# Moving the first loads and the first mixing chunk of an attention, expert and mixing kernel

## The chip, the cores and the metric

The kernel runs on one core of one Trainium2 chip, as one launch. The metric is the time on the device in microseconds (us), the median of three runs. The engines are TensorE (PE, with its weight loads as PEld), VectorE (DVE), ScalarE (ACT), GpSimd (POOL) and SyncE (SP). Each of them runs its own list of instructions in order, and they wait for one another through semaphores.

## What is computed

Three stages follow one another, all in float32, with 2 batches, 768 tokens and 512 features (8 heads of 64).

```python
# attention: key j is kept for query i if 0 <= i - j < 96, or j < 8
scores = q @ k.T / 8 - slope[h] * dist;  a = softmax(scores over kept keys);  x = a @ v
# experts: 8 of them, one per token (its own argmax, or the one of the token before)
out[s] = p[e] * (relu(x[s] @ w1[e]) @ w2[e])
# mixing of each token with the one before it (x is now the experts' output)
x_prev = concatenate([zeros, x[:, :-1]])
xk = mu_k * x + (1 - mu_k) * x_prev;   xr = mu_r * x + (1 - mu_r) * x_prev
k = relu(xk @ w_k);  v = (k * k) @ w_v;  r = sigmoid(xr @ w_r);  result = r * v
```

## The kernel before

**Attention.** Work goes by pairs of heads (4 pairs, `HP`), and in each pair by 12 slots: 2 batches times 6 tiles of 128 queries. For each slot TensorE makes the scores of two heads against a window of keys, DVE adds the bias and finds the maximum, ACT takes the exponential, TensorE turns the probabilities (L1462), DVE copies them out (L1047), and TensorE multiplies them with the values (L1475, L1476, `values(g)`). Scores run three slots ahead of the values. The queries and keys of one batch are turned by `turn_qk` (L1415, four pieces of three tiles) and copied by ACT (`set_qk_t`, L759 to L765). For batch 1 of a pair those four turns are put among the slots, from slot 2 on.

The loads are issued by SP on one DMA queue (q1 in the profile), in the order of its program: for batch 0 four loads of queries and keys (L513), then six loads of values (L519 to L523), then the same for batch 1. One load of queries or keys is 128 x 6 rows of 256 bytes, so 768 packets for data; the six value loads of a batch make 2 x (768 + 480 + 160) = 2816. All four query and key loads of a batch count on one semaphore (`qk_in`), and the first turn waits for all four. The six value loads count on `v_got`, for which `values` waits once per batch. ACT issues two small loads of parameters (L750, L752) on its own queue (q10) at the start, and after its first copies a 768 KB fill of zeros (L769). While it waits for the first keys, TensorE runs `warm_up` (L1405): 5 times 8 transposes of the identity, and 2 times 8 more after the first four turns.

**Experts.** The tokens are sorted into tiles of 128, one expert each; a tile is 24 matmuls of 512 columns for each of its two layers. Every float32 operand is split in two parts, `hi` and `lo`, and a product is three matmuls (`three`, L1610 to L1612). ACT and DVE split the next weights meanwhile. At the end of a tile ACT writes the scaled result (`y_out`, L890) and POOL stores it to `y_tokens`.

**Mixing.** Four chunks of 384 tokens (`CT`), each with 4 blocks of features (`DK`). The weights are the stationary operand for `k` (L1610 to L1612, `bank_a<-x_hi,w_hi` and so on): 8 output blocks (`FK`) times 4 feature blocks times 3 matmuls, 96 matmuls of 384 columns. ACT applies relu (L945), POOL squares (L739), ACT and DVE split the square (L948, L1362). Then come 36 matmuls for `r` and 72 for `v` of 512 columns each.

**The first chunk** is special, since its newest rows may still be in the last expert tile. SP loads its rows as far as stored (`y_first`); TensorE turns them into four banks of PSUM (L1736); ACT copies these to `y_t` (L958); TensorE multiplies `y_out` with a one-hot matrix `last_pick` into four other banks (L1743), which gives the rows of the last tile in their places; DVE adds the two (L1339). Then the mixing runs for n = 0 to 7 (4 feature blocks for `xk`, 4 for `xr`): ACT scales the row before (`prev`, L919), DVE adds the row itself (`mix_one`, L1326), ACT rounds to `x_hi` (L926), DVE takes `x_lo` (L1343). TensorE's matmuls of block d wait for `mix_lo_set` of d, but only for the first output block f = 0; f alternates between two banks, and f = 2 waits for ACT's relu of f = 0, which ACT's program has behind its whole mixing.

## Time and profile before

| | us |
|---|---|
| median of 3 runs | 535.08 (534.84 to 535.63) |
| the profiled execution, its own time | 535.96 |
| its span, first to last instruction | 534.3 |
| PE busy in the span | 510.2 (95%) |
| DVE busy | 331.9 (62%) |
| ACT busy | 258.9 (48%) |
| POOL busy | 147.0 (28%) |

The chain that ended last lies on PE for 89% of the span, on DVE for 5%, on SP's queue for 2% and on DMA, ACT and issue for 1% each. So what counts is where TensorE waits, and where its clock is low. The attention fills about 13 to 130 us, the routing 130 to 154, the experts 154 to 350.5, and the four mixing chunks the rest. A line such as L1610 is a line of the kernel before; a bracket behind a row is the idle time of its engine ahead of it, and what ended it.

### The profile page before, as it was taken

The numbers are of one execution on the slowest core, as the hardware profiler recorded it, in microseconds if no ns is written. First come the engines' busy times: TensorE is split into PE (matmuls) and PEld (weight loads), VectorE is DVE, ScalarE is ACT, GpSimd is POOL, SyncE is SP. The second block draws the span as 40 slices with busy tenths as digits, with TensorE's granted clock in tenths as the row PEclk, the third lists the DMA queues.
The fourth block names the chain that finished last, engine by engine and source line by source line (L and its number), as shares of the span: only waits on it lengthen the run. The fifth ranks groups of instructions, "written<-read, shape, count | busy, mean of one in ns | idle before, by whom it ended". The sixth has DMA issues, their size and how long they took to land.

```text
span 534.3 us, 9124 instructions
## 1 busy us (share of the span) xinstructions
PE 510.2 (95%) x2900; PEld 430.4 (81%) x2901; DVE 331.9 (62%) x644; ACT 258.9 (48%) x548; POOL 147.0 (28%) x197
## 2 busy tenths in 40 slices
PE   8699999998599999999999999979999999999997
PEld 7587888885478888888888888859889889988985
DVE  3378777775757156547392984755468459549691
ACT  3475767663026254738273865566362352443410
POOL 7047000712023222222222232303152243323400
PEclk9799999999589999999999999999999999999999
DMA  9967557693018239375665794211002001100101
GB/s 161 265 172 173 118 116 174 202 340 122 1 61 295 99 98 309 127 270 174 219 230 182 253 399 175 80 59 61 0 1 98 20 0 51 66 0 1 61 0 59
DMA packets 71859, 70.72 MB, mean 132 GB/s; under 512 B 51008, under 2 KB 51024, under 8 KB 71824
## 3 DMA queue, kind: packets, MB, share of 16 engines
q1 hardware_dynamic: 66016, 54.80, 34.2%
q0 software_dynamic: 3824, 12.35, 6.5%
q10 hardware_dynamic: 1984, 3.15, 1.8%
q8 instruction: 16, 0.26, 0.2%
q14 instruction: 19, 0.16, 0.1%
HBM read 58.74 MB, written 11.54 MB: 132 GB/s over the span
## 4 chain that ended last, share of the span: by engine, by line
PE 89%; DVE 5%; SPq 2%; DMA 1%; issue 1%; ACT 1%; DVEq 0%; ACTq 0%
PE bank_a L1610 10%; PE bank_a L1612 10%; PE bank_a L1611 10%; PE bank_c L1610 8%; PE bank_c L1612 8%; PE bank_c L1611 8%; PE bank_b L1612 4%; PE bank_b L1611 4%; PE bank_b L1610 4%; PE bank_b L1462 4%; PE bank_c L1476 4%; PE bank_c L1475 3%; PE bank_b L1653 3%; PE bank_t L1452 3%; PE bank_t L1415 2%; PE bank_a L1452 2%
## 5 line engine op out<-in xcount | busy, mean ns | idle before, releaser
L1261 DVE TENSOR_TENSOR w_lo<-mix_w,w_hi 128x1024 fp32r<-128x1024 f32 x64 | 74.7, 1218 | 0.0
L854 ACT ACTIVATE w_hi<-mix_w 128x1024 fp32r<-128x1024 f32 x64 | 64.2, 1057 | 12.9 <-issue 12.9
L774 ACT ACTIVATE region<-region,neg_max 128x256 f32<-128x256 f32 (+1 forms) x96 | 46.3, 483 | 34.9 <-DVE neg_max L1023 34.9
L1610 PE MATMUL bank_c<-w_hi,hid_hi 128*128 128x512 f32 x128 | 52.8, 412 | 0.0
L1610 PE MATMUL bank_a<-w_hi,xe_hi 128*128 128x512 f32 x128 | 51.4, 402 | 0.5 <-DVE xe_lo L1265 0.5
L1047 DVE COPY region<-bank_b 128x512 f32<-128x512 f32 (+1 forms) x48 | 30.9, 644 | 32.3 <-PE bank_b L1462 30.4
L1612 PE MATMUL bank_a<-w_hi,xe_lo 128*128 128x512 f32 x128 | 50.0, 391 | 0.0
L1612 PE MATMUL bank_c<-w_hi,hid_lo 128*128 128x512 f32 x128 | 50.0, 391 | 0.0
L1611 PE MATMUL bank_a<-w_lo,xe_hi 128*128 128x512 f32 x128 | 49.9, 390 | 0.0
L1611 PE MATMUL bank_c<-w_lo,hid_hi 128*128 128x512 f32 x128 | 49.8, 389 | 0.0
L1610 PE MATMUL bank_a<-x_hi,w_hi 128*128 128x384 f32 x128 | 44.4, 347 | 3.1 <-DVE x_lo L1343 3.0
L707 POOL DMA_INDIRECT y_tokens<-region,row_out x17 | 25.1, 1475 | 73.4 <-ACT region L890 72.5
L1280 DVE TENSOR_TENSOR hid_lo<-bank_b,hid_hi 128x512 fp32r<-128x512 f32 x32 | 22.1, 691 | 36.4 <-ACT hid_hi L879 18.3
L1611 PE MATMUL bank_a<-x_lo,w_hi 128*128 128x384 f32 x128 | 43.9, 343 | 0.0
L1612 PE MATMUL bank_a<-x_hi,w_lo 128*128 128x384 f32 x128 | 43.8, 342 | 0.0
L739 POOL TENSOR_TENSOR region<-region 128x384 f32<-128x384 f32 x32 | 27.4, 858 | 59.0 <-ACT region L945 53.4
L1373 DVE RECIPROCAL region<-region 128x512 f32<-128x512 f32 x12 | 40.2, 3353 | 0.4
L945 ACT ACTIVATE region<-bank_a 128x384 f32<-128x384 f32 x32 | 15.7, 490 | 49.3 <-PE bank_a L1612 49.2
L1293 DVE TENSOR_SCALAR x_tok<-bank_a 128x512 f32<-128x512 f32 x16 | 11.1, 691 | 41.8 <-PE bank_a L1612 41.6
L732 POOL TENSOR_TENSOR x_lo<-region,x_hi 128x384 fp32r<-128x384 f32 x24 | 24.1, 1026 | 43.7 <-ACT x_hi L926 43.7
L1476 PE MATMUL bank_c<-region 128*128 128x64 f32 x192 | 35.4, 273 | 0.0
L1362 DVE TENSOR_TENSOR kk_lo<-region,kk_hi 128x384 fp32r<-128x384 f32 x32 | 24.1, 777 | 15.1 <-ACT kk_hi L948 15.0
(296 smaller groups left out, 1216.1 us busy)
## 6 DMA issues: line engine op xcount, KB each, us to landing
mix_w<-in_moe_w SPq DMA_DIRECT2D x64, 512.0 KB, 5.7
region<-in_q SPq DMA_DIRECT2D x16, 192.0 KB, 3.7
region<-in_k SPq DMA_DIRECT2D x16, 192.0 KB, 4.0
region<-in_v SPq DMA_DIRECT2D x16, 192.0 KB, 2.8
x_rows<-x_tok POOLq DMA_DIRECT2D x4, 768.0 KB, 5.4
out<-region SPq DMA_DIRECT2D x12, 256.0 KB, 2.1
region<-y_tokens ACTq DMA_DIRECT2D x9, 256.0 KB, 2.8
mix_w<-in_moe_w_k SPq DMA_DIRECT2D x4, 512.0 KB, 6.6
```

The costliest lines, as they stand in the source:

```text
L707: pool.indirect_dma_start(out=y_tokens, out_offset=bass.IndirectOffsetOnAxis(ap=row_out[:, 0:1].bitcast(U32), axis=0), in_=y_out, in_offse ...
L739: nc.gpsimd.tensor_tensor(out=kk[:, f % 4, :], in0=relu[:, f % 2, :], in1=relu[:, f % 2, :], op=ALU.mult).then_inc(k_sq, 1)
L774: nc.scalar.activation(src, src, ACT.Exp, bias=neg_max[:, c:c + 1], scale=-1.0, accum_out=row_sum[:, c:c + 1]).then_inc(probs_ready, 1)
L854: nc.scalar.activation(w_hi[s][:, piece(n)], raw[:, piece(n)], ACT.Copy).then_inc(w_hi_split, 1)
L1047: nc.vector.tensor_copy(prob_t_w[:, g % 2, 0:cols], prob_bank[:, 0:cols]).then_inc(probs_t_set, 1)
L1261: tt(w_lo[s][:, piece(n)], raw[:, piece(n)], w_hi[s][:, piece(n)], ALU.subtract).then_inc(w_split[n], 1)
L1373: nc.vector.reciprocal(gate_r[:, m, :], gate_r[:, m, :]).then_inc(r_gate, 1)
L1452: last = mm(score_bank(g, hh)[:, 0:win_cols(i)], q_t[d, b, i * P:(i + 1) * P], k_w[d, b, keys], start=True, stop=True)
L1476: last = mm(pv_bank(hh, i), prob_t_w[:, g % 2, own:own + P], v_in[:, b, i, d], start=i == 0, stop=True)
L1610: mm(out, lhs[0], rhs[0], start=first, stop=False)
L1611: mm(out, lhs[0], rhs[1], start=False, stop=False)
L1612: return mm(out, lhs[1], rhs[0], start=False, stop=last)
```

## The change

Four things are changed.

**Loads.** SP's program now has three of the four query and key loads of batch 0, then the four of batch 1, then the values of both. The fourth (the keys of the second head) is issued by ACT, behind its two parameter loads. The two warm-ups are 3 and 1 groups of 8 instead of 5 and 2.

**Distances.** DVE computes the distances of the windowed case ahead of the branch, mixed with the steps that decide on it; ACT waits for them (`near_set`) inside the branch.

**First chunk, rows.** The turned rows (now matmuls in transpose mode with `start` on the first and no `stop`) and the one-hot product are accumulated in the same bank, `y_bank(d)`, so the copies L958 and the adds L1339 go. ACT's `prev` and DVE's `mix_one` read that bank directly, for all n. Since `prev` reads 383 columns and writes behind column 0, `mix_tmp`'s column 0 is cleared instead of `y_t`'s. The last expert rows `y_out` are written in two halves of 256 columns, in every tile. Four copies of one column (`y_t[:, d, CT]`) are added after the mixing. Two matmuls of 512 columns (`keep_busy`) stand between the products and the first `k` matmul.

**First chunk, keys.** Here four output blocks (`AHEAD`) run together, each in a bank of its own (`k_bank`): for each feature block d, the 12 matmuls of f = 0 to 3, then f = 4 to 7 as before. ACT's loads of the next chunk's rows move from f = 2 to f = 6, its split of `w_r` from ahead of relu to behind the split of the square, and DVE's part of it one f earlier.

The core of the diff:

```diff
+        def y_bank(d):
+            return (bank_t[:, 0, :], bank_b[:, 0, :], bank_c[:, 1, :], bank_c[:, 0, :])[d][:, 0:CT]
+        AHEAD = 4
+        def k_bank(first, f):
+            return (bank_a[:, 0, :], bank_a[:, 1, :], bank_t[:, 1, :], bank_b[:, 1, :])[f if first and f < AHEAD else f % 2][:, 0:CT]
...
+            load_head(sp, q_in, q_tok, 0, 0, 0)
+            load_head(sp, k_in, k_tok, 0, 0, 0)
+            load_head(sp, q_in, q_tok, 0, 0, 1)
+            load_qk(0, 1)
             for b in range(B):
-                load_qk(0, b)
                 load_v(0, b)
...
+            load_head(act, k_in, k_tok, 0, 0, 1)
...
-                    nc.scalar.activation(y_out, bank_c[:, 0, :], ACT.Copy, scale=gains[:, bass.ds(t, 1)]).then_inc(y_out_set, 1)
+                    for half in range(2):
+                        cols = slice(half * Y_HALF, (half + 1) * Y_HALF)
+                        nc.scalar.activation(y_out[:, cols], bank_c[:, 0, cols], ACT.Copy, scale=gains[:, bass.ds(t, 1)]).then_inc(y_out_set, 1)
...
+                    share = mu_rest[:, n // DK, n % DK:n % DK + 1]
+                    if first:
+                        act.wait_ge(last_added, min(n + 1, DK))
+                        nc.scalar.activation(mix_tmp[:, n % 2, 1:CT], y_bank(n % DK)[:, 0:CT - 1], ACT.Copy, scale=share).then_inc(prev_part, 1)
...
                 for n in range(2 * DK):
-                    mix_one(0, n)
-                    if n + 2 < DK:
-                        add_last(n + 2)
-                        dve.wait_ge(y_t_set, n + 2)
+                    mix_one(0, n, y_bank(n % DK))
                     if n >= 1:
                         lo(n - 1)
...
-            warm_up(bank_b[:, 0, :], 5)
+            warm_up(bank_b[:, 0, :], 3)
...
+                if first:
+                    for d in range(DK):
+                        pe.wait_ge(w_split[d], E + 1)
+                        pe.wait_ge(mix_lo_set, d + 1)
+                        for f in range(AHEAD):
+                            last = k_part(f, d)
+                            if d == DK - 1:
+                                last.then_inc(k_done, 1)
+                for f in range(AHEAD if first else 0, FK):
                     if f >= 2:
-                        pe.wait_ge(k_relu, c * FK + f - 1)
+                        pe.wait_ge(k_relu, c * FK + (f - 3 if first and f < AHEAD + 2 else f - 1))
...
+                def add_last(d):
+                    mm(y_bank(d), y_out[:, d * P:(d + 1) * P], last_pick[:, :], start=False, stop=True).then_inc(last_added, 1)
+                turn(0)
+                turn(1)
                 pe.wait_ge(last_pick_set, 1)
+                pe.wait_ge(y_out_set, tiles * 2 + 1)
+                add_last(0)
+                turn(2)
+                add_last(1)
+                pe.wait_ge(y_out_set, tiles * 2 + 2)
+                turn(3)
+                add_last(2)
+                add_last(3)
                 pe.sem_inc(y_turned, CH)
+                keep_busy(2, bank_b[:, 1, :])
```

The order of the instructions shows it at three places. First SP's queue at the start of the program, before and then after; `mix_w` is here the memory that also holds shifted values.

```order
L513 DMA region<-in_q 128x6x64
L513 DMA region<-in_k 128x6x64
L513 DMA region<-in_q 128x6x64
L513 DMA region<-in_k 128x6x64
L519 DMA region<-in_v 128x6x64
L521 DMA mix_w<-in_v 96x5x64
L523 DMA mix_w<-in_v 32x5x64
```

```order
L402 DMA region<-in_q 128x6x64
L402 DMA region<-in_k 128x6x64
L402 DMA region<-in_q 128x6x64 x2
L402 DMA region<-in_k 128x6x64
L402 DMA region<-in_q 128x6x64
L402 DMA region<-in_k 128x6x64
L525 DMA region<-in_v 128x6x64
```

The values of batch 0 stood behind four loads of 768 packets, and stand now behind seven; the loads of batch 1 stood behind them. Next ACT's queue at the start of the program, after the change.

```order
L759 DMA params<-in_n_global 128x2
L761 DMA params<-in_n_local 128x2
L402 DMA region<-in_k 128x6x64
L769 ACT_TABLE_LOAD
L769 ACTIVATE region<-bank_t 128x384 [waits qk_turned]
```

The row of L402 is new there; the other four stood in a row before. Last TensorE's queue from the turn of the first chunk's rows into its first `k` matmuls, before and then after (`region` is `y_out` or a mixed operand, `x_tok` holds `y_first`).

```order
L1736 MATMUL bank_t<-ident,x_tok 128x128 [waits x_lo_set]
L1736 MATMUL bank_t<-ident,x_tok 128x128 x5
L1736 MATMUL bank_b<-ident,x_tok 128x128 x6
L1743 MATMUL bank_c<-last_pick,region 128x384 [waits y_out_set,last_pick_set]
L1743 MATMUL bank_c<-last_pick,region 128x384
L1743 MATMUL bank_a<-last_pick,region 128x384
L1743 MATMUL bank_t<-last_pick,region 128x384 [waits first_set]
L1748 UNCONDITIONAL_BRANCH
L1704 ISA [waits w_split0]
L1610 MATMUL bank_a<-x_hi,w_hi_52 128x384 [waits mix_lo_set]
```

```order
L1753 MATMUL bank_t<-last_pick,region 128x384 [waits y_out_set]
L1749 MATMUL bank_c<-ident,x_tok 128x128 x3
L1753 MATMUL bank_b<-last_pick,region 128x384
L1762 REGISTER_ALU
L1749 MATMUL bank_c<-ident,x_tok 128x128 [waits y_out_set]
L1749 MATMUL bank_c<-ident,x_tok 128x128 x2
L1753 MATMUL bank_c<-last_pick,region 128x384 x2
L1618 MATMUL bank_b<-w_hi_52 128x512 [waits w_split0]
L1618 MATMUL bank_b<-w_hi_52 128x512
L1609 MATMUL bank_a<-x_hi,w_hi_52 128x384 [waits mix_lo_set,w_split0]
```

Only six of the twelve turns now stand ahead of the first product, and the other two groups of three stand between the products.

## Rows read from the trace of the kernel before

**Rows 1.** Busy time by stretch: us, busy and count by engine, clock, DMA share, GB/s
```profile
0.00:13.30 13.30, 10.79 (x80) 9.55 (x81) 4.63 (x24) 5.21 (x14) 9.63 (x41) 1.00 0.92 161
...
17.50:21.50 4.00, 3.99 (x17) 3.02 (x18) 1.10 (x5) 2.07 (x6) 0.00 (x0) 0.50 1.27 214
...
154.10:350.50 196.40, 196.35 (x960) 163.04 (x961) 115.53 (x131) 107.23 (x143) 51.32 (x66) 1.00 0.59 203
...
356.70:377.00 20.30, 19.34 (x97) 17.88 (x98) 14.50 (x21) 13.17 (x26) 6.21 (x7) 0.92 0.12 40
```

**Rows 2.** Timeline, first 22 us: start, us, engine, line, operation, idle before
```profile
1.74 5.88 PE L1405 MATMUL bank_b<-ident 128*128 128x128 f32 x40 [1.74 <-POOL ident L604]
...
7.83 0.55 PE L1415 MATMUL bank_t<-ident,region 128*128 128x128 f32 x3 [0.21 <-DMA region<-in_k]
...
12.57 0.70 PE L1452 MATMUL bank_a<-region 64*128 64x256 f32 x4 [0.33 <-DVE neg_max L1023]
...
17.51 0.87 PE L1415 MATMUL bank_t<-ident,region 128*128 128x128 f32 x3 [4.23 <-DMA region<-in_k]
...
21.44 0.60 PE L1476 MATMUL bank_c<-region 128*128 128x64 f32 x4
```

**Rows 3.** Chain of waits, first 22 us: start, us, what
```profile
10.29 7.08 DMA region<-in_k
```

**Rows 4.** DMA queues, 2 to 5.2 us: packets, MB, share of the engines
```profile
q1 hardware_dynamic: 1730, 0.44, 59.8%
q10 hardware_dynamic: 268, 0.00, 4.0%
```

**Rows 5.** DMA queues, 5.4 to 6.6 us
```profile
q1 hardware_dynamic: 1226, 0.31, 113.5%
```

**Rows 6.** DMA queues, 13 to 15 us
```profile
q10 hardware_dynamic: 298, 0.61, 85.9%
q1 hardware_dynamic: 226, 0.06, 19.7%
```

**Rows 7.** TensorE by stretch: us, busy and count, granted clock, DMA share, GB/s
```profile
14.80:15.00 0.20, 0.00 (x0) 0.50 1.11 417
...
134.40:151.00 16.60, 10.96 (x92) 0.50 0.06 17
```

**Rows 8.** Timeline around the first mixing chunk
```profile
350.89 0.69 ACT L890 ACTIVATE region<-bank_c,gains 128x512 f32<-128x512 f32 x1 [3.87 <-PE bank_c L1612]
...
351.84 1.46 PE L1743 MATMUL bank_c<-last_pick,region 128*128 128x384 f32 x4
...
353.42 1.19 ACT L919 ACTIVATE region<-region,mu_rest 128x384 f32<-128x384 f32 x2 [0.31 <-DVE region L1339]
...
356.75 0.45 PE L1610 MATMUL bank_a<-x_hi,w_hi 128*128 128x384 f32 x1 [2.17 <-DVE x_lo L1343]
...
376.96 0.39 PE L1610 MATMUL bank_b<-wr_hi,x_hi 128*128 128x512 f32 x1
```

**Rows 9.** Chain of waits, first chunk: start, us, what
```profile
355.68 0.55 DVE region L1339
...
358.61 0.48 DVE x_lo L1343
...
359.80 0.48 DVE x_lo L1343
...
362.29 0.32 PE bank_a L1612
...
363.49 0.17 PE bank_a L1611
```

**Rows 10.** Timeline of ScalarE and GpSimd inside the first chunk
```profile
368.83 0.49 ACT L945 ACTIVATE region<-bank_a 128x384 f32<-128x384 f32 x1 [0.23 <-PE bank_a L1612]
...
369.63 1.05 ACT L937 ACTIVATE wr_hi<-mix_w 128x1024 fp32r<-128x1024 f32 x1
...
369.40 0.83 POOL L739 TENSOR_TENSOR region<-region 128x384 f32<-128x384 f32 x1 [1.25 <-ACT region L945]
```

More of the change, by code:

```diff
@@ L931, in chunk @@
                 for f in range(FK + 1):
+                    if f == (6 if first else 2) and not last:
+                        act.wait_ge(y_turned, c * CH + CH)
+                        chunk_in(c + 1)
+                    if f < FK:
+                        act.wait_ge(k_done, c * FK + f + 1)
+                        if f >= 2:
+                            act.wait_ge(k_sq, c * FK + f - 1)
+                        nc.scalar.activation(relu[:, f % 2, :], k_bank(first, f), ACT.Relu).then_inc(k_relu, 1)
+                    if f >= 1:
+                        act.wait_ge(k_sq, c * FK + f)
+                        nc.scalar.activation(kk_hi[:, f - 1, :], kk[:, (f - 1) % 4, :], ACT.Copy).then_inc(k_hi_set, 1)
                     if first and 3 <= f < 3 + WR_PIECES:
@@ L953, in chunk @@
                     chunk_mix(c + 1, False)
-            for d in range(DK):
-                act.wait_ge(first_turned, d + 1)
-                nc.scalar.activation(y_t[:, d, 1:CT + 1], first_rows_bank(d)[:, 0:CT], ACT.Copy).then_inc(first_set, 1)
             chunk_mix(0, True)
@@ L1614, in _, with keep_busy @@
             warm_up(bank_t[:, 1, :], 2)
[L1616 removed]
+            def keep_busy(times, bank=bank_t[:, 1, :]):
                 for n in range(times):
[L1619 removed]
+                    mm(bank, w_hi[0][:, 0:P], w_hi[0][:, 0:512], start=True, stop=True)
             pe.wait_ge(spread_set, 2)
@@ L1695, in turn_chunk, with chunk, k_part @@
                     last.then_inc(y_turned, 1)
-            def chunk(c, last_chunk):
-                for f in range(FK):
+            def chunk(c, first, last_chunk):
+                def k_part(f, d):
+                    return three(k_bank(first, f), [wk_cols(w, d, f) for w in (w_hi[0], w_lo[0])],
+                                 [x[:, d, :] for x in (x_hi, x_lo)], d == 0, d == DK - 1)
+                if first:
+                    for d in range(DK):
+                        pe.wait_ge(w_split[d], E + 1)
[5 more added lines that the diff above has]
+                for f in range(AHEAD if first else 0, FK):
                     if f >= 2:
-                        pe.wait_ge(k_relu, c * FK + f - 1)
+                        pe.wait_ge(k_relu, c * FK + (f - 3 if first and f < AHEAD + 2 else f - 1))
                     for d in range(DK):
                         if f == 0:
-                            pe.wait_ge(w_split[d], E + 1)
                             pe.wait_ge(mix_lo_set, c * 2 * DK + d + 1)
-                        last = three(bank_a[:, f % 2, 0:CT], [wk_cols(w, d, f) for w in (w_hi[0], w_lo[0])],
-                                     [x[:, d, :] for x in (x_hi, x_lo)], d == 0, d == DK - 1)
+                        last = k_part(f, d)
                     last.then_inc(k_done, 1)
                 pe.wait_ge(mix_lo_set, c * 2 * DK + 2 * DK)
+                if first:
+                    pe.wait_ge(y_t_set, DK)
                 pe.wait_ge(wr_lo_set, WR_PIECES)
@@ L1733, in first_chunk, with turn @@
                 pe.wait_ge(x_lo_set, tiles + 1)
-                for d in range(DK):
+                def turn(d):
                     for m in range(CH):
-                        last = nc.tensor.transpose(first_rows_bank(d)[:, m * P:(m + 1) * P], y_first[:, m, d * P:(d + 1) * P], ident[:, :])
-                    last.then_inc(first_turned, 1)
-                pe.wait_ge(last_pick_set, 1)
-                pe.wait_ge(y_out_set, tiles + 1)
-                for d in range(DK):
-                    if d == DK - 1:
-                        pe.wait_ge(first_set, 1)
-                    last = mm(last_rows_bank(d)[:, 0:CT], y_out[:, d * P:(d + 1) * P], last_pick[:, :], start=True, stop=True)
-                    last.then_inc(last_added, 1)
+                        nc.tensor.matmul(y_bank(d)[:, m * P:(m + 1) * P], y_first[:, m, d * P:(d + 1) * P], ident[:, :],
+                                         is_transpose=True, start=m == 0, stop=False)
+                def add_last(d):
+                    mm(y_bank(d), y_out[:, d * P:(d + 1) * P], last_pick[:, :], start=False, stop=True).then_inc(last_added, 1)
+                turn(0)
+                turn(1)
+                pe.wait_ge(last_pick_set, 1)
+                pe.wait_ge(y_out_set, tiles * 2 + 1)
[6 more added lines that the diff above has]
+                add_last(3)
                 pe.sem_inc(y_turned, CH)
+                pe.wait_ge(w_split[0], E + 1)
+                keep_busy(2, bank_b[:, 1, :])
             first_chunk()
-            with pe.Fori(0, CHUNKS - 1) as c:
-                chunk(c, False)
-            chunk(CHUNKS - 1, True)
+            chunk(0, True, False)
+            with pe.Fori(1, CHUNKS - 1) as c:
+                chunk(c, False, False)
+            chunk(CHUNKS - 1, False, True)
 _INS = ['q', 'k', 'v', 'n_global', 'n_local', 'moe_w_gate', 'moe_w_local', 'moe_w1', 'moe_w2',
```

104 lines of the change are left out of this document (39 added, 65 removed).

## The prediction

> **What bounds the kernel now.** I read the busy time by stretch first. In the expert stage TensorE is busy for 196.35 of 196.40 us at full clock [rows 1], so an edit that only touches ACT, DVE or POOL there costs and gives nothing. That leaves the places where TensorE stands or is slow. The timeline shows two. At 17.51 it has stood for 4.23 us for the last key load of batch 1 [rows 2]; after that stall the granted clock is 0.50, the lower of its two levels (1.2 of 2.4 GHz), up to 21.5 [rows 1, 7]. The second is the first mixing chunk: 96 `k` matmuls start at 356.75, 2.17 us late, and `r` follows at 376.96 [rows 8]. That is 20.2 us. The chain of waits says why: at first TensorE gets a block only each 359.80 - 358.61 = 1.19 us, from DVE's `x_lo`, and later matmuls stand 0.32 apart where they stand 0.17 apart at full clock [rows 9]. The change works on exactly these two places.
>
> **Start: the loads.** At 13.27 (12.57 + 0.70) TensorE has the scores of slot 2 and needs the first turn of batch 1; it gets it at 17.51 [rows 2], since its last key load, issued at 10.29, lands 7.08 later, at 17.4 [rows 3]. Ahead of it and with it lie 3072 + 2816 + 3072 = 8960 data packets. In the new order the batch 1 keys lie within the first 6144 packets and the values of batch 0 come last of the same 8960. The queue moved 1226 packets in 1.2 us once alone [rows 5], 1020 a us, so 6144 are through near 10 us and the turn at 13.3 finds its data. What is late next is `values(0)` with its wait on `v_got`: the same 8960 packets, with the same 768 KB fill among them, so I take the same landing, 17.4. Behind `values(0)` TensorE holds the scores of slot 4, for which DVE and ACT wait. By work alone, `values(0)` came 21.44 - 17.51 = 3.93 us after the turn, at half clock. A part of that is ACT and DVE, which the clock does not touch; between 1.97 (all of it halved) and 3.93 I take 3.3, nearer the row. So work allows 16.6 and the load 17.4. Against 21.44 that is a gain of 3.9 (to 17.5, with 0.1 for the handover), and no less of it is kept later: from there on every load of the attention is released by a count of work that comes earlier too.
>
> **Start: what eats into it.** The fourth load of batch 0 moves to ACT's queue q10, behind the parameters. From 2 to 5.2 us q10 moved 268 packets, and q1 1730 [rows 4]: 540 a us, about half of what q1 moves alone [rows 5]. So the keys of head 1 can start at 5.3. The first turn stands at 7.83, released by this load [rows 2]; 3072 packets at these rates (1730 by 5.2, the other 1342 at 1020) are through at 6.5, so landing takes 1.3 more. The new order can't beat 7.8, as the same packets are ahead in sum. If both queues ran on in the slow mode, 540 + 84 = 624 a us shared evenly, 784 packets (768 and 16 for the semaphore) would need 2.5 us, to 7.8, and land at 9.1. I take 8.2, near the fast end, because the slow mode ended with the small packets. A delay of 0.4 is hidden under the wait for the values (16.6 against 17.4).
>
> The clock may not be hidden. The first warm-up is 40 matmuls in 5.88 us, to 7.62 [rows 2]; 24 of them end near 5.2, and TensorE then stands for 3 us. After 13.27 it stood too, and at 14.8 the clock was at 0.50 [rows 7]. If it falls here, the 12 turns and 8 warm-ups, 20 x 0.12 = 2.3 us, take twice that, and ACT's copies behind them end about 1.3 us later (the last warm-ups are not waited for). Then `values(0)` is at 16.6 + 0.4 + 1.3 = 18.3, a gain of 3.1. I put even chances on this. Term A is the middle between 3.9 and 3.1, rounded up for a landing of the values before 17.4: 3.6. Its ends: 4.8 (the values land early, 21.44 - 16.6), and 1.6 (first turn 1.3 later, 1.3 for the clock, 3.93 for the work: 13.27 + 1.3 + 1.3 + 3.93 = 19.8).
>
> TensorE did nothing but transposes in its first 9 us, and its granted clock was 1.00 throughout [rows 1]. The Trainium skill ("TensorE: Matmul & The Clock Gate", Part 4: PE-mode transpose) says that transposes do not count as PE-busy in the same way; by that rule fewer of them change nothing and the start would give 3.9. The trace, which holds the clock on transposes alone, does not agree.
>
> **Distances.** DVE's steps move ahead of the branch, and ACT's first bias then waits for its own copies and DMA issue instead. 0, hidden by ACT's copies; at most 0.2 either way, inside A's ends.
>
> **First chunk: its start.** `y_out` starts at 350.89 and takes 0.69 [rows 8]. Half of it I put at 0.42, so the first product starts at 351.45 instead of about 351.8. Eight records of the products, 4 of them in 1.46 us [rows 8], give 0.65 for one product and 0.15 to drain it: done at 352.3. ACT's `prev` starts there and not at 353.42 [rows 8], where it stood behind the copies and DVE's add. A second add of 0.55 stood on DVE at 355.68, right ahead of the `x_lo` that releases TensorE [rows 9]; it goes too, but ACT's `prev(1)` waits for the second product and the three turns ahead of it. Step by step: `prev(0)` 352.4 to 352.9, `prev(1)` 353.3 to 353.8, `x_hi` to 354.4, `x_lo` to 355.2. The `k` matmuls start at 355.3 instead of 356.75, 1.4 us earlier. Reading PSUM instead of SBUF I price at 0 (between -0.1 and +0.1 an instruction, 16 of them). The two `keep_busy` end by 355.2, under that wait.
>
> **First chunk: its length.** A block now brings 12 matmuls, 12 x 0.174 = 2.1 us, against the 1.19 between two blocks [rows 9]. So TensorE no longer waits for mixing: 96 x 0.174 = 16.7 us. What could be late next is ACT. It is free of the mixing near 362.4 (1.4 earlier), and then gives per f a relu of 0.49 and a split of about as much, POOL a square of 0.83, and twice 1.05 for `w_r` [rows 10]. Laid out, relu of f = 4, which f = 6 on TensorE waits for, ends at 368.1; TensorE comes there at 355.3 + 72 x 0.174 = 367.8. Cost 0.4. `w_r` is split by 370.9, before `r`. So `k` ends at 355.3 + 16.7 + 0.4 = 372.4 against 376.96. Term B is 4.5; it has three parts, 1.4 start, 1.4 waits and 1.7 clock (3.4 us at half clock, of which half is lost). Ends: 5.1 without ACT's wait and with a start 0.2 sooner; 2.3 if the clock falls again (1.7) and ACT holds TensorE 0.9 instead of 0.4.
>
> **The rest.** `y_out` in halves costs ACT some 0.15 in each tile; TensorE waits for it only a layer later, so 0, and 17 x 0.15 = 2.5 if that cover were gone. From 130 to 154 us TensorE is sparse and its clock was 0.50 for 16.6 us [rows 7]; when it rises again depends on when work meets it, so a shift by 4 us may give or take up to 1. I take 0.
>
> **Sum.** 3.6 + 4.5 = 8.1. The profiled execution took 535.96 (span 534.3 and 1.66 around it), so it would take 527.9. It lies 0.88 above the median, 535.08, from which I subtract the same: 527.0.
>
> **Rivals.**
> *The start gives little.* The values land no earlier than before and the clock is down, so A is its lower end 1.6: 529.0. For it: the idle at 5.2, and q10's slow packets. Against it: the packet count.
> *Both give more.* The values land before they are needed, the clock holds, ACT never holds TensorE: A 4.6, B 5.0, 525.5. The handover from one wait to the next speaks against both at once.
> *The first chunk turns ACT-bound.* If relu, split and square run one behind the other for f = 4 to 7, or the clock falls, B is 2.3: 529.2. For it: ACT has three kinds of work there. Against it: its sum for a block, about 1 us, is under TensorE's 2.1.
> *The moved key load makes it slower.* From 13 to 15 us q10 moved 298 packets while q1, with work queued, moved 226 [rows 6]. But if the load goes at q10's own early rate, 268 in 3.2 us, 784 packets need 9.3 us from 5.3: 14.6, landed at 15.9, first turn 8.0 later. Then `values(0)` is at 13.27 + 8.0 + 3.93 = 25.2, with 1.9 for the clock 27.1, A is -5.7, and the time 535.08 + 5.7 - 4.5 = 536.3. It decides from a first turn at 15.7 on; a turn between 14 and 15.6 gives no change. What speaks against it is that the early packets were of 8 bytes, and the load's are of 256.
> The Trainium skill ("DMA: Bandwidth & Descriptors", Queues, rings and completion order) says that each DMA engine takes turns between its queues. By that the load gets at least its half of 1020 a us, is through at 6.8 and lands at 8.1. With 298 to 226 packets the trace roughly agrees.
>
> **Chances.** Forecast 0.57 (own range 526.0 to 528.3); start gives little 0.19; both more 0.12; ACT-bound 0.06; slower 0.03; no change 0.03. A change of under 0.2% (1.1 us) can't be told from none. So faster 0.94, same 0.03, slower 0.03. The range takes in the two rivals near it and not the sum of their worst: 525.2 to 530.2.
>
> **What would show it.** First turn at 7.8 to 9, batch 1's turn at 13.3 to 15 without a wait for keys, `values(0)` released by a DMA of values near 17.5; `k` matmuls from 355.3 - 3.6 = 351.7 on, 17.1 us until `r`, at clock 1.00, with one short wait for ACT's relu. The forecast is wrong if the first turn waits for the key load past 9, if the clock is at 0.50 inside the `k` matmuls, or if experts or routing change in length by over 1 us.

## The result and the profile after

The changed kernel takes 527.37 us in the median of 4 runs (525.79 to 530.09), the kernel before 535.36 (534.84 to 537.35) beside it: a ratio of 0.985, 95% interval 0.983 to 0.988. It is faster by 8.0 us; 527.0 was predicted. The profiled execution was the slowest of the four, 530.09 (span 528.4), so against the 535.96 of before the two traces differ by 5.9 only. A ratio compares a kernel with the kernel before that ran in the same series. Medians and ratios leave out slow executions, those more than 1.5% above the fastest of the same kernel (below, two of one_bank and one of key_on_sp).

Busy time by stretch, the stretches of [rows 1] moved with the work (us, busy and count of PE, PEld, DVE, ACT, POOL, granted clock, DMA share, GB/s):

```profile
0.00:13.30 13.30, 8.45 (x56) 7.57 (x57) 3.85 (x23) 4.83 (x12) 9.58 (x41) 1.00 0.93 157
13.30:18.10 4.80, 2.72 (x21) 1.64 (x17) 2.76 (x12) 4.13 (x16) 0.00 (x0) 1.00 1.18 296
19.00:26.50 7.50, 7.50 (x38) 6.47 (x34) 2.48 (x9) 2.31 (x8) 0.49 (x1) 0.54 1.17 275
153.30:349.50 196.20, 196.20 (x960) 162.82 (x961) 115.52 (x130) 109.46 (x158) 52.01 (x66) 1.00 0.58 203
354.40:371.10 16.70, 16.70 (x98) 16.70 (x98) 14.43 (x24) 13.15 (x27) 6.75 (x7) 1.00 0.11 34
```

The experts are as long as before (196.2), and the first chunk's `k` matmuls take 16.7 us with no gap at clock 1.00, where [rows 1] had 20.3 at 0.92. The row to stop at is the third: TensorE is busy all the time, but with 38 matmuls in 7.5 us at clock 0.54.

The timeline of TensorE at the start, against [rows 2]:

```profile
1.74 4.77 PE L1404 MATMUL bank_b<-ident 128*128 128x128 f32 x24 [1.74 <-POOL ident L613]
8.22 0.55 PE L1414 MATMUL bank_t<-ident,region 128*128 128x128 f32 x3 [1.71 <-DMA region<-in_k]
12.95 0.70 PE L1451 MATMUL bank_a<-region 64*128 64x256 f32 x4 [0.33 <-DVE neg_max L1037]
18.04 0.43 PE L1475 MATMUL bank_c<-region 128*128 128x64 f32 x2 [2.05 <-DMA mix_w<-in_v]
```

The first turn comes at 8.22. The 4.23 us of waiting for keys at 17.51 are gone; batch 1's turn is at 13.58 and waits for no load. The wait is now in front of `values(0)`: 2.05 us, for the shifted values. The chain of waits has that load where [rows 3] had the keys:

```profile
11.89 6.11 DMA mix_w<-in_v
```

and the queues from 13 to 15 us show what shares the engines with it, as in [rows 6]:

```profile
q10 hardware_dynamic: 216, 0.44, 65.5%
q1 hardware_dynamic: 561, 0.14, 51.5%
```

q10 is the fill of zeros; it takes the larger share of the engines.

The timeline around the first chunk, against [rows 8 to 10]:

```profile
350.08 0.84 ACT L903 ACTIVATE region<-bank_c,gains 128x256 f32<-128x256 f32 x2 [3.89 <-PE bank_c L1611]
...
350.60 0.91 PE L1753 MATMUL bank_t<-last_pick,region 128*128 128x384 f32 x2
...
351.62 0.58 ACT L933 ACTIVATE region<-bank_t,mu_rest 128x383 f32<-128x383 f32 x1 [0.70 <-PE bank_t L1753]
...
353.68 0.55 DVE L1347 TENSOR_TENSOR x_lo<-region,x_hi 128x384 fp32r<-128x384 f32 x1
...
354.42 0.37 PE L1609 MATMUL bank_a<-x_hi,w_hi 128*128 128x384 f32 x1
```

```profile
366.22 0.47 ACT L954 ACTIVATE region<-bank_a 128x384 f32<-128x384 f32 x1
```

```profile
371.09 0.40 PE L1609 MATMUL bank_b<-wr_hi,x_hi 128*128 128x512 f32 x1
```

From the last expert's last group of matmuls (350.30 before, 349.48 after) to the first `k` matmul it was 6.45 us and is 4.94; from there to `r` 20.21 and 16.67. ACT's relu of f = 4 is done at 366.69, and TensorE would need it at 354.42 + 72 x 0.174 = 366.95: it arrives 0.3 ahead, not 0.3 late.

How far the changed kernel is ahead, place by place, in the two traces:

| | before | after | ahead |
|---|---|---|---|
| `values(0)` | 21.44 | 18.04 | 3.4 |
| DVE starts to divide the first block of rows (its reciprocal) | 29.29 | 29.55 | -0.3 |
| the same for the 16th and last block | 122.89 | 121.28 | 1.6 |
| first expert matmul | 154.15 | 153.24 | 0.9 |
| last expert's last matmuls | 350.30 | 349.48 | 0.8 |
| first `k` matmul | 356.75 | 354.42 | 2.3 |
| `r` | 376.96 | 371.09 | 5.9 |

So the chunk gives 5.05, and the start, which is 3.4 ahead at 18 us, keeps 0.8 in this execution. That is the question of the experiments: what takes 2.6 us of the start's gain, and whether it always does. Of these, 0.7 is lost between the last block and the first expert matmul (1.6 to 0.9); no run looks into that part, and it stays open.

### The profile page after: what moved, and what is told of

The parts are those of the page before. It is cut to its first block, busy times and chain, and to the rows that moved or that the text cites. A ratio compares the mean times of both kernels' runs of the same rounds, so it can differ in the third digit from the quotient of the medians.

```text
span 528.4 us, 9095 instructions
## 1 busy us (share of the span) xinstructions
PE 507.0 (96%) x2878; PEld 428.6 (81%) x2879; DVE 328.8 (62%) x644; ACT 259.3 (49%) x560; POOL 148.5 (28%) x197
## 4 chain that ended last, share of the span: by engine, by line
PE 91%; DVE 3%; SPq 2%; DMA 2%; issue 1%; ACT 0%; DVEq 0%; ACTq 0%; POOLq 0%
PE bank_a L1609 10%; PE bank_a L1611 10%; PE bank_a L1610 10%; PE bank_c L1609 8%; PE bank_c L1611 8%; PE bank_c L1610 8%; PE bank_b L1611 4%; PE bank_b L1609 4%; PE bank_b L1610 4%; PE bank_c L1475 4%; PE bank_b L1461 4%; PE bank_c L1474 3%; PE bank_b L1652 3%; PE bank_t L1451 3%; PE bank_a L1451 2%; PE bank_t L1414 2%
## 5 line engine op out<-in xcount | busy, mean ns | idle before, releaser
L1609 PE MATMUL bank_a<-x_hi,w_hi 128*128 128x384 f32 x120 | 40.6, 338 | 0.0
L1610 PE MATMUL bank_a<-x_lo,w_hi 128*128 128x384 f32 x120 | 40.6, 338 | 0.0
L1611 PE MATMUL bank_a<-x_hi,w_lo 128*128 128x384 f32 x120 | 40.5, 338 | 0.0
L954 ACT ACTIVATE region<-bank_a 128x384 f32<-128x384 f32 x30 | 14.7, 491 | 45.7 <-PE bank_a L1611 44.8
L1475 PEld LDWEIGHTS bank_c<-region 128*128 128x128 f32 x192 | 29.2, 196 | 2.3 <-DMA mix_w<-in_v 2.3
```

Of the source, the lines that this page charges most:

```text
L1475: last = mm(pv_bank(hh, i), prob_t_w[:, g % 2, own:own + P], v_in[:, b, i, d], start=i == 0, stop=True)
L1609: mm(out, lhs[0], rhs[0], start=first, stop=False)
L1610: mm(out, lhs[0], rhs[1], start=False, stop=False)
L1611: return mm(out, lhs[1], rhs[0], start=False, stop=last)
```

## Experiments

**One part alone.** First the changed kernel once more, then with the loads and warm-ups as before, then the kernel before with only loads and warm-ups changed, then the changed kernel with its fill of zeros later.

> The changed kernel once more, beside the others on the same chip. Its four times so far lie at 525.8, 525.9, 528.8 and 530.1 us, and the traced one is the slowest. Theory one (clock at the start): the slow ones are those in which the granted clock falls to 0.50 after the wait for batch 0's values at 18 us; then times fall again into two groups 2 to 4 us apart, and a profile with a time near 526 shows clock 1.00 from 18 to 25 us. Rival (a chip's difference): all times here lie within 1 us of one another, at one level.

```diff
 chunk_only: the changed kernel, with
-            load_head(sp, q_in, q_tok, 0, 0, 0) ... load_qk(0, 1) ... load_head(act, k_in, ...)
+            for b in range(B):
+                load_qk(0, b)
+                load_v(0, b)
+            warm_up(bank_b[:, 0, :], 5) ... warm_up(bank_c[:, 1, :], 2)
 loads_only: the kernel before, with the opposite edit
 fill_late: the changed kernel, with
-            fill_zeros()                    (ACT)
+            sp.wait_ge(consts_pool, 6)      (SP, behind the last load of values)
+            sp.dma_start(y_tokens[1:1 + CT, :]..., zeros...).then_inc(zero_filled, 16)
```

> Loads and warm-ups as in the kernel before, the rest as changed: the first chunk's part alone. From the two traces the stretch from the last expert matmul to the first r matmul shrank from 26.7 to 21.6 us. Theory one (the gains are independent): 5.05 less than the kernel before, 530.0 to 530.6, and that stretch again at 21.6. Rival (the start's gain is what shifts the clock or collisions of later stages, so the parts don't add): 528.5 or less, or over 532.

> The kernel before with the new load order, the key load on ACT's queue and the shorter warm-ups only. Theory one: the last expert matmul ends 0.8 to 4 us earlier than before, according to whether the clock falls at 18 us, so 531.2 to 534.5; values(0) is released by a value load near 18.0, and the first turn of batch 1 at 13.6 waits for no load. Rival (the loads give nothing, their whole gain is eaten): 535 or more.

> The changed kernel with the 768 KB fill of zeros issued by SP at the end of the attention instead of by ACT at 10.6 us. In the changed kernel q10 moved 393 of the fill's packets between 13 and 17 us, while batch 0's values were due. Theory one (the fill delays the values, the idle costs clock): the values land 1 to 2 us earlier, near 16.5, TensorE idles under 1 us before values(0), the clock holds at 1.00 through 25 us, and the kernel takes 524.5 to 525.5. Rival (the packets of 256 bytes alone set the landing): values(0) stays at 17.8 to 18.1 and the time equals the changed kernel's.

Measured, beside a kernel before of 536.49 (533.67 to 537.50; the ratios are not those of the medians, which are up to 0.003 lower). The columns behind the ratio are places in the one trace of each kernel, as in the table above; "again" is after_again:

| | median (from to) | ratio, 95% | `values(0)` | first block | last block | last experts | `k` to `r` |
|---|---|---|---|---|---|---|---|
| again | 529.61 (528.42 to 531.88) | 0.990, 0.986 to 0.994 | 17.93 | 25.63 | 120.30 | 347.98 | 16.99 |
| chunk_only | 530.84 (526.40 to 532.36) | 0.990, 0.983 to 0.996 | 21.59 | 31.09 | 122.31 | 349.92 | 16.69 |
| loads_only | 534.54 (531.30 to 537.61) | 0.999, 0.996 to 1.001 | 17.91 | 25.61 | 117.62 | 345.65 | 20.20 |
| fill_late | 526.00 (525.11 to 527.33) | 0.983, 0.979 to 0.987 | 16.76 | 24.43 | 116.58 | 344.59 | 16.68 |

The chunk's gain is the same with the old loads (5.65 in the medians, 5.05 by places), and the loads alone leave the chunk at 20.20. chunk_only keeps the distances, the halves of `y_out` and `keep_busy`; no run takes these back one by one, so their share is not shown.

The start's gain is another matter. loads_only gives 2.0 in the median, and the interval of its ratio holds 1.000, although its trace is 5.3 ahead at the last block; on top of the chunk the start gives 530.84 - 529.61 = 1.2 in the medians of this series and nothing in the ratios (0.990 both). And the same changed kernel is 3.9 us earlier at the first block in its second trace. The start's gain depends on something that varies from run to run. The times of "again" fit neither of its two theories: they are no two groups and not within 1 us, and an execution of 528.90 had the clock at 1.00 where the theory expected that of one near 526.

The late fill, expected at 524.5 to 525.5, is 3.6 below "again" in the medians; the intervals of their ratios overlap only at their ends. In the traces 1.2 of it is there at `values(0)` (17.93 to 16.76) and at the first block; the rest comes behind it.

**The clock.** The busy time by stretch of "again" in the same 7.5 us:

```profile
19.00:26.50 7.50, 7.05 (x60) 5.87 (x57) 4.67 (x18) 4.41 (x16) 0.00 (x0) 1.00 1.16 265
```

60 matmuls at clock 1.00 against 38 at 0.54, after an idle of 1.85 us in place of 2.05. So the wait for the values is not only late work: in some executions the clock is at 0.50 after it. Of the 3.9 us at the first block 0.6 is something else, an add of VectorE that took 0.77 us in place of 0.17 (below); 3.3 go with the clock. At the last expert matmuls the two traces are only 1.5 apart (349.48 and 347.98). A test fills that idle with 16 transposes into a free bank.

```diff
+                    if g == LAG_PV:
+                        for n in range(16):
+                            nc.tensor.transpose(bank_c[:, 1, 0:P], ident[:, :], ident[:, :])
                     if g >= LAG_PV:
                         values(g - LAG_PV)
```

> The changed kernel with 16 transposes of the identity into a free bank on TensorE ahead of the first values matmul, where it idles for about 2 us (16.0 to 18.0). One of the two traces of the changed kernel has the clock at 0.50 from about 19 to 26.5 us and its first division on DVE at 29.55; the other has 1.00 and 25.63. Theory (the idle makes the clock fall): with the idle filled, values(0) is still at 17.9 to 18.1, the clock stays 1.00 up to 28 us and the first division is at 25.5 to 26. Rival (the clock falls for another reason, or the fill work delays the values by more than it saves): clock 0.50 in 19 to 26 us, or values(0) past 18.5. The time lies near the faster runs of the changed kernel either way, since the collision of DVE with GpSimd stays.

The timeline and the busy time of that kernel:

```profile
15.72 1.91 PE L1545 MATMUL bank_c<-ident 128*128 128x128 f32 x16
17.83 0.66 PE L1475 MATMUL bank_c<-region 128*128 128x64 f32 x4 [0.20 <-DMA mix_w<-in_v]
```

```profile
12.00:19.00 7.00, 6.44 (x50) 4.55 (x46) 3.70 (x20) 4.98 (x19) 0.00 (x0) 1.00 1.20 258
19.00:26.50 7.50, 7.50 (x63) 6.47 (x62) 4.67 (x18) 4.51 (x16) 0.00 (x0) 1.00 1.01 223
```

The clock held and the first block was reached at 25.53. That is one trace, and the clock also held in four of six traces with the idle left open (below), so it is not shown that the transposes held it. The time is 528.44 (ratio 0.990, 0.984 to 0.996), no better than the changed kernel: its third block was at 41.34, as in "again" (41.35), while loads_only had it at 38.45. A second loss of about 3 us lies between the first block and the third.

**A small add that stretches.** In the traces the add in front of the reciprocal (128 x 6 elements) usually takes 0.17 us and sometimes ten times that. The timeline of the kernel before, VectorE and GpSimd:

```profile
41.73 2.18 DVE L1033 TENSOR_SCALAR row_rec<-row_sum 128x6 f32<-128x6 f32 x1
```

```profile
41.54 2.35 POOL L659 TENSOR_TENSOR w_lo<-mix_w,w_hi 128x1024 fp32r<-128x1024 f32 x1
```

41.73 + 2.18 = 43.91 and 41.54 + 2.35 = 43.89: it ends when GpSimd's instruction ends. It is the same in every trace, wherever the add starts inside one of GpSimd's subtractions or casts (1.04 us). What it costs can be read from all 14 traces: from the first block to the third it takes 11.9 to 13.4 us where the second and third add lose up to 0.7 us together, and 14.7 to 15.8 us where they lose 2.0 to 3.3. I first tried another form of the add, on the kernel before and on fill_late:

```diff
-                ts(row_rec[:, cols], row_sum[:, cols], 1e-9, None, ALU.add).then_inc(dve_chain, 1)
+                stt(out=row_rec[:, cols], in0=row_sum[:, cols], scalar=1e-9, in1=row_sum[:, cols], op0=ALU.mult, op1=ALU.add).then_inc(dve_chain, 1)
```

> The kernel before with one DVE instruction in another form: row_sum + 1e-9 as scalar_tensor_tensor (row_sum * 1e-9 + row_sum) in place of tensor_scalar, 16 times, 128 x 6. In the trace of before this tensor_scalar takes 0.17 us as a rule, but 2.18 and 1.16 us in two blocks, ending each time within 0.1 us of the end of GpSimd's tensor_tensor w_lo. Theory (the form waits for GpSimd's access to the memory, another form does not): all 16 take under 0.3 us, and the kernel is 1.5 to 3.5 us faster than before. Rival (DVE waits for GpSimd whatever the form, or the row only mirrors a wait of another kind): durations over 1 us stay where GpSimd runs, and the time equals before.

> The changed kernel with both: the fill of zeros issued late by SP, and the division's addition as scalar_tensor_tensor. Theory: the start keeps its whole gain, values(0) at 16.8, and no DVE instruction of the attention waits for GpSimd; the last expert matmul starts near 344.0 and the kernel takes 522.5 to 525. Its runs spread less than those of the changed kernel (under 2 us). Rival (the spread and the loss lie in the routing or in the chip): 525 to 528 as with the late fill alone.

535.54 for before_port (ratio 0.998, 0.995 to 1.000) and 525.91 for fill_late_port (0.982, 0.979 to 0.984; fill_late had 0.983): no gain. In before_port's trace three of the adds started well inside one of GpSimd's instructions and took 0.63, 0.47 and 0.48 us; the third add of the kernel before, 2.18 us there, came 0.08 ahead of one here and took 0.16. The timeline of fill_late_port:

```profile
37.12 2.29 DVE L1049 SCALAR_TENSOR_TENSOR row_rec<-row_sum 128x6 f32<-128x6 f32 x1
```

```profile
37.03 2.35 POOL L671 TENSOR_TENSOR w_lo<-mix_w,w_hi 128x1024 fp32r<-128x1024 f32 x1
```

The new form waits too. I took this as "the form does not matter", which was too much: it has two inputs in SBUF. So the last two tests take the add away (`row_sum` is at least 1, 1e-9 is lost in it), and take GpSimd's long operation away (the low part of the first expert's weights is then left out).

```diff
 fill_late_recip: fill_late, with
-                ts(row_rec[:, cols], row_sum[:, cols], 1e-9, None, ALU.add) ...
-                nc.vector.reciprocal(row_rec[:, cols], row_rec[:, cols]) ...
+                nc.vector.reciprocal(row_rec[:, cols], row_sum[:, cols]) ...
 fill_late_quiet: fill_late, with
-                nc.gpsimd.tensor_tensor(out=w_lo[0]..., in0=raw..., in1=w_hi[0]..., op=ALU.subtract) ...
+                nc.gpsimd.tensor_copy(w_lo[0][:, piece(n)], w_hi[0][:, piece(n)]) ...
```

> The changed kernel with the zero fill issued later by SP, and in the attention DVE's small add (row_rec<-row_sum, 128x6) left out: the reciprocal reads row_sum directly. In earlier runs this add stretched from 0.17 to 1.2 to 2.3 us and ended each time with GpSimd's tensor_tensor w_lo; with the add written as another operation it stretched the same way. Theory 1 (what waits for GpSimd is any DVE instruction that only touches SBUF, whatever its form): the reciprocal now takes the stall, at least one of the first three is over 0.5 us and ends with an end of w_lo; time as fill_late, 526 (525 to 527.5). Theory 2 (only the two-operand-speed forms such as this add wait, the reciprocal does not): every reciprocal is 0.19 to 0.2 us, TensorE has no gap at 38 to 44 us, rec2 at most 37.9 and rec15 at 116.6 or before; time 524 to 525.5.

> The changed kernel with the late fill, and GpSimd's four subtractions w_lo of expert 0 (128x1024, 2.36 us each) replaced by copies with one input (about 1.04 us each), so the low part of the first expert's weights is left out. Theory 1 (DVE's small add is held by GpSimd's two-input operation): no row_rec add is over 0.3 us, rec2 at 37.7 or before, clock 1.00 from 28 to 58 us, rec15 at 116.6 or before; time 524.5 to 525.5 against 526.0 for the kernel with the late fill alone. Rival (any GpSimd operation holds it, or something else at this place does): adds of up to 1.04 us beyond 0.17, ending with a copy's end, or of 1.2 to 2.3 as before; time 525.5 to 527.

Beside a kernel before of 535.34: fill_late_recip 525.08 (524.91 to 526.47; ratio 0.982, 0.978 to 0.986), fill_late_quiet 524.95 (524.52 to 525.55; 0.981, 0.977 to 0.985). Beside fill_late's ratio of 0.983 (0.979 to 0.987) that is no difference in time that the intervals can tell. So leaving out the add is not shown to make the kernel faster, and what follows is read from the traces. In fill_late_recip the timeline has a reciprocal that starts inside a GpSimd operation:

```profile
88.06 0.19 DVE L1049 RECIPROCAL row_rec<-row_sum 128x6 f32<-128x6 f32 x1
```

```profile
87.73 1.04 POOL L669 CAST w_hi<-mix_w 128x1024 fp32r<-128x1024 f32 x1 [41.65 <-DMA mix_w<-in_moe_w]
```

and the view of its line has all 16:

```profile
L1049 DVE RECIPROCAL row_rec<-row_sum x16: 180/185/191, 24.0 to 116.1; 128x6 f32<-128x6 f32 x16
```

None waited, though three started clearly inside one of GpSimd's. In fill_late_quiet the add still meets a copy:

```profile
88.42 0.53 DVE L1049 TENSOR_SCALAR row_rec<-row_sum 128x6 f32<-128x6 f32 x1
```

```profile
87.88 1.04 POOL L669 CAST w_hi<-mix_w 128x1024 fp32r<-128x1024 f32 x1 [44.69 <-DMA mix_w<-in_moe_w]
```

88.95 against 88.92: a cast holds the add too, to its own end, so a shorter operation holds it less (at most 0.70 here). Not everything of GpSimd's does: the last add of each trace starts within 0.01 us of a DMA issue by GpSimd (0.76 us) and takes 0.17. Theory 1 of fill_late_recip, that any SBUF-only instruction waits, falls; theory 2 stands, with the third block at 36.89 and the last at 116.13 (fill_late 37.70 and 116.58, fill_late_port 39.44 and 118.32). Theory 1 of fill_late_quiet, that only GpSimd's two-input operation holds the add, falls as well.

The Trainium skill ("SBUF — State Buffer", Who interferes with whom) has a rule for it: VectorE and GpSimd share one pair of ports as an exclusive lock for a whole instruction; `tensor_scalar` can enter a two-port mode, and a VectorE instruction with two inputs in SBUF needs it against a GpSimd instruction that reads SBUF, while one with one input outside those modes doesn't contend. The traces agree with all three: 2.18 us for the `tensor_scalar`, 2.29 for the form with two inputs, 0.19 for the reciprocal. No run here shows the reverse, GpSimd held by VectorE.

**The four banks alone taken back.** In the changed kernel `AHEAD` is 0, so the first chunk mixes block after block in two banks, but still reads its rows from the shared banks.

```diff
-        AHEAD = 4
+        AHEAD = 0
-                        pe.wait_ge(mix_lo_set, d + 1)        (in the loop that is now empty)
```

> The changed kernel with the k matmuls of the first chunk one output block after the other in two banks, as before (no four banks together), all else as changed. From the last expert matmul, the k matmuls start 4.94 later and r 16.67 after that in the changed kernel, against 6.45 and 20.2 before. Theory (the four banks give the waits and the clock back, the shared banks give the start): k starts 4.9 later as changed, but is paced by x_lo, 1.19 a block; k to r lasts 18.5 to 20.2, so the kernel is 2 to 3.5 us slower than the changed one. Rival (the earlier start alone brings the gain, ACT's new order fills in): k to r within 17.5, and the time as changed.

531.47 (529.55 to 536.96) beside 536.08; ratio 0.992, 0.989 to 0.995. From the last experts to `k` 4.92, `k` to `r` 20.07. Busy time by stretch, the chunk and two stretches of the attention:

```profile
357.90:377.90 20.00, 17.71 (x97) 16.43 (x97) 14.99 (x25) 13.28 (x27) 6.54 (x7) 1.00 0.13 40
34.00:40.00 6.00, 4.84 (x34) 4.21 (x34) 4.97 (x19) 2.39 (x10) 2.73 (x3) 0.84 0.98 302
40.00:49.00 9.00, 9.00 (x40) 7.04 (x39) 4.41 (x15) 3.42 (x13) 7.84 (x5) 0.50 0.41 72
```

So the earlier start (1.5) comes with the shared banks, and the four banks give all of the shorter run (3.4 of 20.07), although here no part of it was at half clock. Its first four blocks took 4.07 us for 2.09 us of matmuls (2.0 of waits for mixing; 4.70 in the kernel before, where the clock fell among them), and at 365.36 it waited for a relu, as loads_only did for 1.09:

```profile
365.36 0.45 PE L1609 MATMUL bank_a<-x_hi,w_hi 128*128 128x384 f32 x1 [1.17 <-ACT region L954]
```

The other two rows show what can follow a stretched add. With an add of 1.69 us at 32.83 TensorE is idle for 1.16 of 6 us, waiting for DVE's copy behind it:

```profile
36.08 0.63 PE L1461 MATMUL bank_b<-ident,region 128*128 128x128 f32 x4 [1.16 <-DVE region L1061]
```

Then the clock is at 0.50 for 9 us: 40 matmuls, where "again" does 69. From the third block to the eighth it takes 37.35 us against 32.1. In "again" adds of 1.39 and 1.64 us left 0.86 of the same 6 us idle, and the clock stayed at 1.00. With one trace of each, that the idle made the clock fall is not shown.

**The rest of the start.** Two small parts taken back in the changed kernel: ScalarE's load of keys issued by SP, and the long warm-ups.

```diff
 key_on_sp
-            load_head(act, k_in, k_tok, 0, 0, 1)
+            load_head(sp, k_in, k_tok, 0, 0, 1)      (SP, fourth)
 warm_long
-            warm_up(bank_b[:, 0, :], 3) ... warm_up(bank_c[:, 1, :], 1)
+            warm_up(bank_b[:, 0, :], 5) ... warm_up(bank_c[:, 1, :], 2)
```

> The changed kernel with the fourth load of batch 0 (keys of head 1) issued by SP as its fourth transfer and no longer by ScalarE. Theory (the order of the loads gives the start's gain, the second queue nothing): first turn at 7.8 to 8.3 instead of 8.22, batch 1's turn at 13.3 to 13.9 and values(0) at 17.5 to 18.1; time the changed kernel's within 0.5, 527.4 to 529.6. Rival (the second queue matters, since SP issues one transfer after the other): first turn later by 0.5 to 1 us, values(0) still at 18, as it waits for its own load; time again the same within 0.5. A third way: first turn at 7.3 or before and values(0) by 17.2, then ScalarE's queue cost something, and the time is 0.5 to 1 below the changed kernel's.

> The changed kernel with the warm-ups as long as before (5 and 2 instead of 3 and 1 rows of eight). Theory (the start waits for loads, and the clock was 1.00 in either kernel up to 12 us): first turn 8.1 to 8.7, values(0) at 17.9 to 18.1, time the changed kernel's within 0.7. Rival (the shorter warm-ups are part of the gain, since 40 transposes end only at 7.62 and the last ones stand ahead of the turns): first turn 0.3 to 0.8 later, at 8.6 to 9.0, and batch 1's turn at 14.0 to 14.4; values(0) still near 18, so again the time within 0.7. Whether the first values fall in a half-clock stretch decides 3.9 us of the profiled run in either case: rec0 at 25.6 or at 29.5.

527.09 (525.82 to 528.41; ratio 0.985, 0.980 to 0.989) and 527.94 (526.22 to 530.30; 0.987, 0.982 to 0.991): both as the changed kernel. With the load on SP the first turn came at 7.80, batch 1's at 13.14 and `values(0)` at 17.44, each 0.4 to 0.6 earlier; the second queue gives nothing and costs half a microsecond, which the total does not resolve. With the long warm-ups the first turn was at 8.48 and `values(0)` at 17.92, and this execution lost the clock behind its wait of 1.65 us (0.54 from 19 to 26.5). Its first block, at 30.96, also stands behind an add of 2.35 us. Of seven traces with the new loads and the fill at its old place, one had its idle filled (hold_clock). Of the other six, two fell to 0.50 there, after idles of 2.05 and 1.65 us, and four did not, after 1.57, 1.85, 1.90 and 1.97. So the length of this idle alone does not decide it; what does stays open.

## Why the prediction was right, and where not

**The first turn, the keys.** 8.2 predicted, 8.22 measured; q1 moved 1593 packets and q10 273 in 2 to 5.2 us. Batch 1's turn waits for no load. The packet count of the queue was enough for both. With all keys on SP the first turn came at 7.80, the 7.8 that the prediction gave as the least.

**What is late next.** It was named (`values(0)`, on its load) and put at 17.5; it came at 18.04, 17.93, 17.91, and 17.44 with the keys on SP. The landing was about 0.5 late. The fill was taken over with the old landing, 17.4, at no price of its own: with it out of the way `values(0)` starts at 16.55 to 16.9 in four traces. Work alone was to allow 16.6; in fill_late_recip it allows 16.0 (0.53 of waiting before 16.55).

**The clock.** It was given even chances of falling between the warm-ups and the first turn, since 24 transposes were to end near 5.2 and leave 3 us idle. They took 4.77 us, to 6.51, and left 1.71: from 4 to 6 us TensorE did 12 of them, and 18 in the kernel before, both at a granted clock of 1.00. Why they were slower is open. The clock fell there in 2 of 10 traces with short warm-ups (fill_late and fill_late_quiet, 0.53 and 0.50 from 8 to 11), the two with the longest idle, 2.24 and 2.40; the other eight had 1.04 to 1.71. It moved batch 1's turn to 14.5, 0.9 later for 1.3 expected, and cost about 0.2 at `values(0)`. In the profiled execution of the changed kernel it was at 1.00 up to about 19. Another fall was missed: behind the wait for the values, in two of six traces; in the profiled one it goes with 3.3 us at the first block. The prediction gave that new wait a length and no clock.

**"No less of it is kept later."** This step failed. Of 3.4 us at 18 us the profiled pair keeps 0.8 at the last expert. The lead there was 0.8, 0.6 (warm_long), 2.3 ("again", hold_clock), 3.1 (key_on_sp), 4.7 (loads_only) and -2.7 (one_bank) in traces with the new loads and the fill at its old place, all against one trace of the kernel before, which varies itself (531.1 to 537.5 us over the series). The prediction reasoned that every later load is released by a count of work that comes earlier; the traces show two things beside the loads that take the lead away, and both start anew with every shift of the work: half clock, behind the wait for the values or later, and VectorE's add meeting GpSimd, which takes between nothing and 3.3 us from the first block to the third. In the profiled pair it is the clock: at the first block 3.3 of the lead are gone with it and 0.4 with the adds (0.77 against 0.38 us). To the third block the lead comes back to 1.6, mostly since there the adds lose 0.5 us, and 2.0 in the kernel before. In "again" it is the other way round: the clock held, and the adds lose 2.7. What makes the clock fall in one execution and not in the next is open.

**Term A.** It was 3.6, with a range of 1.6 to 4.8. The first medians leave 8.0 - 5.05 = 3.0 for the start; the series that took the parts apart gives 2.0 for it alone and 1.2 on top of the chunk, and the profiled pair kept 0.8. So A was too high by every comparison of medians. That the sum, 527.0, came within 0.4 of 527.37 is in part luck: by the first medians A was 0.6 too high and B 0.55 too low. In the next series the same kernel was at 529.61.

**The first chunk's start.** 5.0 us from the last experts (355.3 - 350.3) predicted, 4.94 measured: 1.5 gained for 1.4. Each step of it, `prev`, `x_hi`, `x_lo`, stands within 0.3 us of its predicted place, moved by the 0.8 of the last experts.

**Its length.** 17.1 predicted, 16.67 measured. The 0.4 for ACT did not come: relu of f = 4 ends 0.3 before it is needed. The rest, 16.7 for 96 matmuls, came as it was put. Term B was 4.5 and measured 5.05, and it repeats in every trace with four banks (16.7 to 17.0 from `k` to `r`). The half clock of the kernel before was put at 1.7 of it; one_bank, which had the clock at 1.00, was as long (20.07), since a relu wait of 1.17 came in its place. So the clock alone would have given back next to nothing. By its first four blocks waiting costs 2.0, which leaves 1.5 of the 3.5 to the clock; the prediction had 1.4 and 1.7.

**The rivals.** "Both give more" came true for the chunk alone: B was at its 5.0 and A below. "The start gives little" had A at 1.6, which lies between the 1.2 and the 2.0 of the separate runs; it named the idle at 5.2 and slow packets on q10 for it, and in the profiled pair neither took anything. The chunk bound by ACT and the slower case on q10 did not happen; q10 did get in the way, with the fill (1.2 us at `values(0)`) and hardly with the keys (0.4 us at the first turn).

## What to carry over

A wait that is taken out of the start is worth what the next wait leaves, less what is lost on the way, and that part changes from run to run. Where the time differs between runs by more than the effect, compare place by place, and trace the same kernel twice: the second trace of the changed kernel was 3.9 us earlier at the first block and 1.5 at the last experts, with nothing changed. Of what runs beside GpSimd, look for small VectorE instructions whose time sometimes is ten times the usual; here a reciprocal with one SBUF input was not held where the add was. The four kernels with the fill later have the lowest ratios here, 0.981 to 0.983, against 0.985 to 0.990 for the changed kernel and its variants with the fill at its old place and four banks. Leaving the add out as well (fill_late_recip, 525.08 beside 535.34, with a spread of 1.6 us) makes no difference to the ratio that its interval can tell.

## What the hardware showed unexpectedly

- A VectorE add of 0.17 us took up to 2.35 us, always to the end of a GpSimd subtraction of 2.36 us or cast of 1.04 us in which it began; a reciprocal of the same size with one input never did (16 of 16 at 0.18 to 0.19, three of them begun inside such an instruction).
- TensorE's clock was at 0.50 for about 7 us behind an idle of 2.05 or 1.65 us in two traces, and stayed at 1.00 behind idles of 1.57 to 1.97 in four others, and in the one trace with 16 transposes in the idle. In one_bank it was at 0.50 for 9 us and more behind an idle of 1.16.
- From 13 to 15 us, with the fill (q10) present, q1 moved 561 packets, and 1310 with the fill later: beside a long transfer on another queue it moved less than half.
